# Two phases per layer with the gated values in DRAM, and the second matmul as seven products of blocks

## What was changed

Each layer becomes two phases over all nine blocks. Phase one makes the hidden values of all eight pairs of columns (16 chunks a block), gates them and stores them to a tensor in DRAM, 512 KB for each of 72 pairs of a block and its columns. Attention of the next batch lies between those chunks in the first seven blocks. Phase two loads the gated values pair by pair into three buffers, and does the second matmul as seven products as well: GpSimd makes three new sums out of the four blocks of a pair (and overwrites one) in four operations, ScalarE rounds the seven blocks to fp32r in one operation, VectorE takes the low parts in another, and TensorE runs 42 matmuls of 256 columns for a pair. The products accumulate over the eight pairs in eight PSUM banks, two sets of four; when a block is done VectorE puts the results together in five operations a set (finish_y), after a copy by ScalarE. w_out needs sums of blocks too, made by GpSimd. One SBUF area holds w_in or w_out of the layer, and the pairs of the next weights are loaded, summed, rounded and split as those of the last block are done with. The partial results in DRAM and their addition are gone.

```diff
-PASSES = 4
-HF = DF // 2
-NPAIR = NF // 2
-STEPS = PASSES * NB
+LAYERS = 2
+NP = DF // (2 * P)
+PAIRS = NB * NP
-CHUNKS = [("a", 0), ("a", 1), ("b", 0), ("b", 1), ("a", 2), ("a", 3), ("b", 2), ("b", 3)]
+CHUNKS = [(kind, 2 * g + i) for g in range(NP // 2) for kind in ("a", "b") for i in range(2)]
+PRODUCTS = [("P1", 0, 0, 2, 0), ("P7", 4, 4, 2, 1), ("P2", 2, 2, 0, 0), ("P6", 5, 5, 0, 1),
+            ("P4", 3, 6, 1, 0), ("P5", 1, 1, 1, 1), ("P3", 6, 3, 3, 0)]
+W_LAST_AT = {4: [0], 5: [1], 8: [2], 9: [3], 12: [4], 13: [5]}
+W_LAYER_TWO = {1: [2], 2: [3], 5: [4], 6: [5], 9: [6], 11: [7]}
...
+            def store_g(n):
+                s, p = divmod(n, NP)
+                layer, blk = divmod(s, NB)
+                if layer == 0:
+                    sp.wait_ge(silu_done, n + 1)
+                else:
+                    sp.wait_ge(swish_done, n - PAIRS + 1)
+                sp.dma_start(g_dram[layer, blk, p], g_raw[:, n % 3].rearrange("p a n -> p (a n)")).then_inc(g_stored[n % 3], 16)
+
+            def load_g(n):
+                r, p = divmod(n, NP)
+                layer, blk = divmod(r, NB)
+                if n >= 3:
+                    sp.wait_ge(g_split, n - 2)
+                else:
+                    sp.wait_ge(x_stored, 16 * STORED[TILES])
+                    sp.wait_ge(kv_pooled, HEADS)
+                sp.wait_ge(g_stored[n % 3], 16 * (n // 3 + 1))
+                sp.dma_start(g_in[:, n % 3, :4].rearrange("p a n -> p (a n)"), g_dram[layer, blk, p]).then_inc(g_loaded[n % 3], 16)
...
+            def add_g(n):
+                b11, b12, b21, b22, t3, t2, t4 = (g_in[:, n % 3, i] for i in range(7))
+                pool.wait_ge(g_loaded[n % 3], 16 * (n // 3 + 1))
+                nc.gpsimd.tensor_tensor(t3, b22, b12, ALU.subtract).then_inc(g_added, 1)
+                pool.wait_ge(g_added, 4 * n + 1)
+                nc.gpsimd.tensor_tensor(b12, b12, b11, ALU.subtract).then_inc(g_added, 1)
+                pool.wait_ge(g_added, 4 * n + 2)
+                nc.gpsimd.tensor_tensor(t2, b22, b12, ALU.subtract).then_inc(g_added, 1)
+                pool.wait_ge(g_added, 4 * n + 3)
+                nc.gpsimd.tensor_tensor(t4, b21, t2, ALU.subtract).then_inc(g_added, 1)
...
+            for layer in range(LAYERS):
+                for i in range(3):
+                    add_g(PAIRS * layer + i)
+                    sums(2 * layer + 1, 2 * i)
+                    if i < 2:
+                        sums(2 * layer + 1, 2 * i + 1)
+                sums(2 * layer + 1, 5)
+                add_g(PAIRS * layer + 3)
+                sums(2 * layer + 1, 6)
+                add_g(PAIRS * layer + 4)
+                sums(2 * layer + 1, 7)
+                for n in range(PAIRS * layer + 5, PAIRS * (layer + 1)):
+                    add_g(n)
...
-            def unit(s, j, f):
...
-                    nc.tensor.matmul(dst, w[0], g[0], start=f == 0, stop=False)
-                    nc.tensor.matmul(dst, w[0], g[1], start=False, stop=False)
-                    last = nc.tensor.matmul(dst, w[1], g[0], start=False, stop=f == NF - 1)
...
+            def second(r, p):
+                layer, blk = divmod(r, NB)
+                n = NP * r + p
+                if blk == 0:
+                    pe.wait_ge(w_split, NP * (2 * layer + 1) + p + 1)
+                pe.wait_ge(g_split, n + 1)
+                for i in range(2):
+                    if p == 0 and blk:
+                        pe.wait_ge(y_ready[i], r)
...
+                    for name, wb, gb, bank, half in PRODUCTS:
+                        dst = sets[layer][i][bank][:, half * HB:(half + 1) * HB]
+                        w = [t[:, p, wb * HB:(wb + 1) * HB] for t in (w_hi, w_lo)]
+                        g = [g_hl[:, n % 3, hl, gb * HB:(gb + 1) * HB] for hl in range(2)]
+                        (s_hi, s_lo), (m_hi, m_lo) = (g, w) if layer else (w, g)
+                        s_hi, s_lo = s_hi[:, i * P:(i + 1) * P], s_lo[:, i * P:(i + 1) * P]
+                        nc.tensor.matmul(dst, s_hi, m_hi, start=p == 0 and name in OPENS, stop=False, skip_group_check=True)
+                        nc.tensor.matmul(dst, s_hi, m_lo, start=False, stop=False, skip_group_check=True)
+                        done = nc.tensor.matmul(dst, s_lo, m_hi, start=False, stop=p == NP - 1, skip_group_check=True)
...
+            def round_g(n):
...
+                    wait_pair(act, n - 3)
+                nc.scalar.activation(g_hl[:, n % 3, 0], g_in[:, n % 3].rearrange("p a n -> p (a n)"), ACT.Copy).then_inc(g_rounded, 1)
...
+            def swish(n):
+                dve.wait_ge(relu_done, n - PAIRS + 1)
+                nc.vector.scalar_tensor_tensor(g_raw[:, n % 3], relu[:], 6.0, g_raw[:, n % 3], ALU.min, ALU.mult)\
+                    .then_inc(swish_done, 1)
...
+            def split_w(ph, p):
+                dve.wait_ge(w_rounded, NP * ph + p + 1)
+                nc.vector.tensor_tensor(w_lo[:, p], w_raw[:, p], w_hi[:, p].bitcast(fp32), ALU.subtract).then_inc(w_split, 1)
+
+            def split_g(n):
+                dve.wait_ge(g_rounded, n + 1)
+                nc.vector.tensor_tensor(g_hl[:, n % 3, 1], g_in[:, n % 3].rearrange("p a n -> p (a n)"),
+                                        g_hl[:, n % 3, 0].bitcast(fp32), ALU.subtract).then_inc(g_split, 1)
+
+            def finish_y(r, i):
...
+                nc.vector.scalar_tensor_tensor(y[:, 0:5:4], one, scale, y[:, 5].unsqueeze(1).to_broadcast([P, 2, HB]),
+                                               ALU.mult, ALU.add).then_inc(y_chain, 1)
...
+                nc.vector.scalar_tensor_tensor(y[:, c12], four[:, 0], scale, y[:, 4], ALU.mult, ALU.add).then_inc(y_ready[i], 1)
```

More of the change, by code:

```diff
@@ L97, in banks_of @@
 def banks_of(e):
-    kind, c, step_one = e[0], e[1] % CT, e[1] < 2 * CT
+    kind, c = e[0], e[1] % CT
     if kind == "kt":
         return (0,)
[L101 to L107, removed]
+    if kind in ("qt", "pv"):
+        return (6 + c % 2,)
+    return (0, 1) if kind in ("s", "pt") else ()
 def bank_uses():
-    counts, before, by_step = [0] * 8, {}, []
+    counts, before = [0] * 8, {}
     for s in range(FREE):
-        for place in range(END + 1):
+        for place in range(U):
             for e in events(s, place):
@@ L167, in direct @@
     at = b * S + c * P - to * BLK
-    count = min(ROWS[c], BLK - at)
-    return (at, 0, count) if to and count > 0 else None
-DIRECT = [direct(t) for t in range(TILES)]
+    count = max(0, min(ROWS[c], BLK - at))
+    return at, count
+SPANS = [spans(t) for t in range(TILES)]
+STORED = [0]
+for _t in range(TILES):
+    STORED.append(STORED[-1] + (1 if _t >= FIRST and SPANS[_t][1] < ROWS[_t % CT] else 0))
+PARTLY = [0]
+for _t in range(TILES):
+    PARTLY.append(PARTLY[-1] + (1 if _t >= FIRST and 0 < SPANS[_t][1] < ROWS[_t % CT] else 0))
+PRODUCTS = [("P1", 0, 0, 2, 0), ("P7", 4, 4, 2, 1), ("P2", 2, 2, 0, 0), ("P6", 5, 5, 0, 1),
+            ("P4", 3, 6, 1, 0), ("P5", 1, 1, 1, 1), ("P3", 6, 3, 3, 0)]
+OPENS = ("P1", "P2", "P4", "P3")
+CLOSES = ("P7", "P6", "P5", "P3")
 def build(nc, q, k, v, w_in1, w_out1, w_in2, w_out2, out):
@@ L277, in build @@
         x_loaded = sem("x_loaded")
-        part_loaded = sem("part_loaded")
-        x_first_stored = sem("x_first_stored")
+        g_loaded = [sem(f"g_loaded{i}") for i in range(3)]
+        g_stored = [sem(f"g_stored{i}") for i in range(3)]
         x_stored = sem("x_stored")
@@ L340, in build @@
         h_done = sem("h_done")
-        uh_done = sem("uh_done")
-        w1_last_summed = sem("w1_last_summed")
+        swish_done = sem("swish_done")
         g_split = sem("g_split")
-        xy_read = sem("xy_read")
-        acc_read = sem("acc_read")
+        y_chain = sem("y_chain")
+        y_ready = [sem(f"y_ready{i}") for i in range(2)]
         bank_read = [sem(f"bank_read{i}") for i in range(8)]
[L350 to L364, removed]
+        def weights_in(ph, p):
+            raw, sums = w_raw[:, p, :8 * P], w_raw[:, p, 8 * P:]
+            if ph % 2 == 0:
+                r = raw.rearrange("p (k n) -> p k n", k=NK)
+                s3, s2, s4 = (sums[:, i * 2 * P:(i + 1) * 2 * P].rearrange("p (c f) -> p c f", c=2) for i in range(3))
+                return (r[:, 0:2, 0:P], r[:, 0:2, P:], r[:, 2:4, 0:P], r[:, 2:4, P:]), (s3, s2, s4)
+            return tuple(raw[:, i * HB:(i + 1) * HB] for i in range(4)), tuple(sums[:, i * HB:(i + 1) * HB] for i in range(3))
@@ L469, in _ @@
             sp.dma_start(q_fifth[:ROWS[FIRST]], q_rows(FIRST)).then_inc(first_q_loaded[FIRST], 16)
-            load_w1(0, 2)
-            load_w1(0, 3)
-            for i in range(2):
-                load_w2(0, i)
+            load_w(0, 2)
+            load_w(0, 3)
             for i in range(2):
@@ L477, in _ @@
                 load_kv(i)
[L478 to L491 removed]
+            for p in range(4, NP):
+                load_w(0, p)
@@ L492, in _ @@
+            for s in range(NB):
+                last = s == NB - 1
+                if s:
```

(235 more changed lines are left out.)

814 lines of the change are left out of this document (267 added, 547 removed), and 5 rows, old and new, of the table PLAN_FIRST.

## The computation

```python
B, H, S, D = 8, 8, 576, 64
k_p = k.reshape(B, H, S // 8, 8, D).mean(axis=3)
v_p = v.reshape(B, H, S // 8, 8, D).mean(axis=3)
attn = softmax(q @ k_p.T / sqrt(D))
x = (attn @ v_p)                      # to (B * S, H * D) = (4608, 512)
h = x @ moe_w_in                      # (512, 2048)
x = (h * sigmoid(h)) @ moe_w_out      # (2048, 512)
h = x @ moe2_w_in
out = (h * clip(h + 3, 0, 6) / 6) @ moe2_w_out
```

## The kernel as it stood

| what | value |
|---|---|
| median of three runs | 1691.77 us (1689.41 to 1692.2) |
| span of the profiled execution | 1691.8 us |
| TensorE matmul busy | 1672.3 us, 99% |
| VectorE busy | 1051.9 us, 62% |
| ScalarE busy | 726.3 us, 43% |
| GpSimd busy | 336.8 us, 20% |
| DMA | 145.86 MB, mean 86 GB/s |
| mean granted TensorE clock | 0.994 |
| one matmul of the first product, 128x256 (L624 on xy) | mean 289 ns |
| one matmul of the second product, 128x512 (L709 in layer one, L715 in layer two) | mean 408 and 390 ns |

### Profiler output for the unedited kernel

How to read it: one execution, slowest core, us unless ns; L and a number is a source line. 1 busy time by engine, 2 the same in 40 slices (tenths; PEclk the granted TensorE clock), 3 DMA queues, 4 the chain that set the end, 5 groups by cost and what they waited for, 6 DMA issues and landing times. The chain is left out here.

```text
span 1691.8 us, 28004 instructions
## 1 busy us (share of the span) xinstructions
PE 1672.3 (99%) x11361; PEld 1504.0 (89%) x11361; DVE 1051.9 (62%) x1581; ACT 726.3 (43%) x1182; POOL 336.8 (20%) x431
## 2 busy tenths in 40 slices
PE   8899999999999999999999999999999999999999
PEld 7888988898899999999999899999999999999998
DVE  8856656755646755555557755555557866666664
ACT  4555555555544433333334433443344533333332
POOL 6755534643105300000005300000005300000000
PEclk9899999999999999999999999999999999999999
DMA  8343333443212322222223311111112422222221
GB/s 219 81 117 103 108 109 105 118 115 103 71 44 97 131 75 78 79 75 75 78 78 107 104 53 51 52 54 52 51 53 86 138 79 78 76 77 78 78 69 56
DMA packets 129024, 145.86 MB, mean 86 GB/s; under 512 B 47488, under 2 KB 73088, under 8 KB 128896
## 3 DMA queue, kind: packets, MB, share of 16 engines
q1 hardware_dynamic: 79152, 127.95, 23.1%
q10 hardware_dynamic: 49744, 16.13, 3.8%
HBM read 96.86 MB, written 47.19 MB: 85 GB/s over the span
## 5 line engine op out<-in xcount | busy, mean ns | idle before, releaser
L1240 DVE TENSOR_TENSOR g_lo<-g_raw,g_hi 128x1024 fp32r<-128x1024 f32 x144 | 188.7, 1313 | 11.6 <-ACT g_raw L932 11.6
L920 ACT COPY x_sum<-xy 128x256 f32<-128x256 f32 x144 | 52.6, 366 | 294.8 <-PE xy L626 294.8
L624 PE MATMUL xy<-xr_hi,w1r_hi 128*128 128x256 f32 x576 | 166.5, 289 | 6.6 <-DVE w1s_lo L1344 3.2
L1207 DVE TENSOR_TENSOR x_sum<-xy,x_sum 128x256 f32<-128x256 f32 x144 | 60.7, 421 | 171.0 <-ACT x_sum L920 171.0
L625 PE MATMUL xy<-xr_lo,w1r_hi 128*128 128x256 f32 x576 | 163.9, 285 | 0.0
L626 PE MATMUL xy<-xr_hi,w1r_lo 128*128 128x256 f32 x576 | 163.8, 284 | 0.0
L709 PE MATMUL acc<-g_hi,w_hi 128*128 128x512 f32 x400 | 163.2, 408 | 0.0
L1231 DVE TENSOR_TENSOR g_raw<-zw,x_sum 128x512 f32<-128x512 f32 x144 | 99.1, 689 | 96.4 <-PE zw L626 96.3
L710 PE MATMUL acc<-g_lo,w_hi 128*128 128x512 f32 x400 | 156.8, 392 | 0.0
L711 PE MATMUL acc<-g_hi,w_lo 128*128 128x512 f32 x400 | 156.6, 391 | 0.0
L529 POOL TENSOR_TENSOR w_sum<-w_raw 128x256 f32<-128x256 f32 x13 | 12.5, 962 | 707.4 <-DMA w_raw<-in_moe_w_in_dram 706.7
(11 more groups left out here) (216 smaller groups left out, 4855.3 us busy)
## 6 DMA issues: line engine op xcount, KB each, us to landing
partial<-y_stage SPq DMA_DIRECT2D x72, 256.0 KB, 2.0
y_part<-partial SPq DMA_DIRECT2D x18, 1024.0 KB, 6.0
x_raw<-first_layer_t SPq DMA_DIRECT2D x18, 1024.0 KB, 8.0
x_raw<-attended_t SPq DMA_DIRECT2D x10, 1024.0 KB, 8.1
first_layer_t<-y_stage SPq DMA_DIRECT2D x36, 256.0 KB, 2.0
out_dram<-y_stage SPq DMA_DIRECT2D x36, 256.0 KB, 2.0
w_raw<-in_moe_w_in_dram SPq DMA_DIRECT2D x16, 512.0 KB, 4.5
kv_stage<-in_v_dram SPq DMA_DIRECT2D x56, 144.0 KB
```

Source lines behind the costliest of these rows:

```text
L624: nc.tensor.matmul(dst, s_hi[i], m_hi[i], start=first and i == 0, stop=False, skip_group_check=True)
L1240: nc.vector.tensor_tensor(g_lo[:, p], g_raw[:, p % 2], g_hi[:, p].bitcast(fp32), ALU.subtract)\
```

## Timing with the edit

The kernel now needs 1.6% more time.

The kernel became slower by 1.6%: 1718.56 us median (1717.53 to 1721.06) against 1691.99 us, a ratio of 1.0159 with the interval 1.0145 to 1.0174. The prediction was 1,667 us, between 1,642 and 1,700.

A forecast was written before the change was run, and what follows sets the result against it. TensorE, busy 99% of the span, was taken as the bound. Its stream loses 60 us; waits of 49 us, partly overlapping, were taken as 35 given back, so 1,667 us, range 1,642 to 1,700.

The forecast's parts named there:

- the stream: TensorE's own matmuls, whole kernel: 3,456 of 512 columns (786 us) become 6,048 of 256 (726 us), losing 60 us.
- attention: Attention falling wholly between the first matmul's chunks, with more VectorE work in step one: 8 us given back.
- the full stream of phase two: Second phase: GpSimd needs about 5.0 us a pair against TensorE's 5.04, no slack; 10 us added for all pairs.
- the ends of blocks: Block ends, the result's chain of adds against the next block's bank: 4 us.
- The estimate of the contention itself: Second phase, each pair: GpSimd's sums 3.25 us alone plus 1.75 beside VectorE's split, about 5.0 us.
- The strongest rival of the prediction: Second phase: VectorE and GpSimd hinder each other more, 5.5 us a pair, 66 us, about 1,720 us; chance of slower 0.16.
- the first blocks of phase two: First block of each second phase: GpSimd also sums weight pairs 5 to 7; TensorE waits 6 us each, 12.
- layer two's first and last block of phase one: Six weight splits of 2.1 us beside about 33 us of VectorE work in 40.3 us: 10 us.
- changes of phase: Changes of phase and the kernel's tail, priced together: 5 us.

## Looking back

### Why the prediction was wrong

It said that TensorE's stream shortens by 60 us, that feeding it gives back 35, and that the kernel gets faster, 1,667 us. It took 1,718.6 us, 26.6 more than before. The main cause is the three places where one phase ends and the next begins. I call the last block of a phase and the first of the next a turn; the six blocks at the three turns take 78.7 us more than the 40.3 us that each block without attention takes elsewhere.

**Right: the stream.** Matmuls of 256 columns start 0.12 us apart in the second phase as in the first. A block's two phases take 80.6 us where its two steps took 83.9: 58 us in 18 blocks against the 60 forecast.

**Right: attention.** 8 us were put down for it; the seven blocks with attention take 8.3 us more than their shorter stream asks for. The size is right; that the waits come from VectorE, as the prediction had it, was not tested.

**Wrong in the harmless direction: the full stream of phase two.** 10 us were counted for GpSimd and VectorE hindering each other at every pair, and 4 for the ends of blocks. Both cost nothing, since the blocks between the turns take 40.3 us with TensorE without a gap. The estimate of the contention itself was good: a pair of gated blocks was to cost GpSimd 5.0 us of the 5.04 that TensorE takes. (The 1.72 us of its row were a sum beside a split of 1,024 elements; beside one of 1,792 a sum takes 2.40 us.) The changed kernel shows it in the timeline of GpSimd, with a split of VectorE (DVE) among the rows:

```profile
1502.10 0.74 POOL L523 TENSOR_TENSOR g_in<-g_in 128x256 f32<-128x256 f32 x1
1502.92 0.74 POOL L525 TENSOR_TENSOR g_in<-g_in 128x256 f32<-128x256 f32 x1
1503.74 0.74 POOL L527 TENSOR_TENSOR g_in<-g_in 128x256 f32<-128x256 f32 x1
1503.90 2.46 DVE L1279 TENSOR_TENSOR g_hl<-g_in,g_hl 128x1792 fp32r<-128x1792 f32 x1 [2.36 <-ACT g_hl L978]
1504.56 2.40 POOL L529 TENSOR_TENSOR g_in<-g_in 128x256 f32<-128x256 f32 x1
1506.92 0.74 POOL L523 TENSOR_TENSOR g_in<-g_in 128x256 f32<-128x256 f32 x1
```

From one first sum (L523) to the next are 4.82 us, 0.2 us under TensorE's 5.04. Pairs that meet no split take only 3.2 us, and over a whole block of layer one's phase two GpSimd was busy 32.4 of 40.3 us, so it kept up. The strongest rival of the prediction, pairs of 5.5 us throughout, came near the measured time with 1,720 us, but by luck, as its mechanism did not occur; its 66 us alone, on 1,692 less 60, would give 1,698.

**The step that failed: the turns between phases.** They were priced at 12 us for the first blocks of phase two, 10 for layer two's first and last block of phase one, and most of 5 for changes of phase, some 27 us. The first blocks of phase two took 33.3 us more than the full stream, layer two's first and last block of phase one 24.9, and layer one's last blocks of its two phases 20.5, together 78.7. This is the main cause of the measured outcome: without it the span would be 53 us shorter than before. In 55.9 of the 78.7 us TensorE has no matmul. Three things were missed.

First, the fixed order of ScalarE and VectorE. The prediction added up how busy these engines are and did not lay the moment at which a piece of work is asked for beside the moment at which its input is there. In layer two's last block of phase one, ScalarE comes to the rounding of the first pair of w_out while its load is still under way and GpSimd has not summed it, and stands there 7.3 us; what TensorE needs next is behind it, and TensorE waits 6.8 us. VectorE was not short of time, being busy 39.7 of this block's 57.8 us. The same happens at the end of layer one's phase two, where ScalarE stands 11.4 us ahead of the first rounding of the next w_in, which is placed before that of the next gated pair. ScalarE's timeline of the changed kernel:

```profile
906.07 1.70 ACT L978 ACTIVATE g_hl<-g_in 128x1792 fp32r<-128x1792 f32 x1 [8.01 <-POOL g_in L529]
919.16 1.70 ACT L963 ACTIVATE w_hi<-w_raw 128x1792 fp32r<-128x1792 f32 x1 [11.39 <-POOL w_raw L517]
```

With the same work placed later, and nothing left out, the two last blocks of phase one fell from 48.8 and 57.8 us to 40.6 and 45.2. The kernel fell only to 1,704.8 us. The work then crowds the first blocks of phase two (56.7 and 61.9 us instead of 55.3 and 58.2), and at the turn between the layers another wait took the place of the one that went: TensorE's waits for gated pairs fell from 9.1 to 1.9 us, but it waited 5.7 us for the last block's adds, which stood on VectorE behind splits. So order was shown to be the cause in the last blocks of phase one; between the layers the two blocks kept 17.9 of their 19.4 us.

Second, GpSimd's sums of the next weights, and what stands behind them. The prediction saw that GpSimd has no slack, and gave 6 us per layer for its sums of the last weight pairs. An engine that takes 4.8 of 5.04 us for most gated pairs catches up slowly. With the sums of the next weights replaced by one fill, the kernel took 1,689.3 us, 29 us less than with them, the largest effect of one edit: 17.3 us came back in the last blocks of phase one, where ScalarE waits for the sums, and 10.9 in the first blocks of phase two. With the later places as well, where the last blocks are held up less, leaving the sums out took 5.6 and 8.9 us from the two first blocks of phase two, which is the sums' own part there. With VectorE's splits of the next weights replaced by a fill the kernel took 1,704.4 us, 14 less, and with sums and splits both replaced 1,680.8.

Third, the clock. The prediction had no term for it. Around the turns the granted clock stands at half, 1.2 of 2.4 GHz, for 44.4 us in all, and each such stretch begins in a wait of TensorE or right behind one: one of 10.2 us at 920.9, in the wait from 918.4 to 925.8; one of 6.8 us at 1296.4, in the wait from 1291.5 to 1298.3. Of the 44.4 us, 10.1 lie in waits; in the rest 152 matmuls start 0.21 us apart instead of 0.12, which is about 14 us of the 78.7. The other 64 us are the waits, with some 3 us of small delays. The Trainium skill, page "TensorE: Matmul & The Clock Gate", section "Part 1: The HAM clock gate", has TensorE's clock gated in this way: lower after it has not been busy, full again after sustained work. The rows agree with the direction: blocks between the turns stand at 1.00, five of the six blocks at the turns at 0.88 to 0.96. The sixth stands at 1.00 although TensorE waits 7.4 us in it, so not every wait brings the clock down.

What stays open is the rest at the turns. With sums and splits of the next weights both left out, 36.2 us remain there, and with the work in later places and the sums left out 36.8. The trace of the latter names a part: GpSimd waits 6.8 us for the load of the fourth gated pair, which is issued behind the store of the last gated values. How much of the rest is this load, and how much the result's chain of adds and ScalarE's rounding, was not separated.

### What to carry to other kernels

A saving spread thinly over a full stream (here 3.2 us in a block of 80) is easily paid back at the few places where the stream changes over, so price each such place by laying out, engine by engine in program order, when each piece of work is asked for and when its input can be there. An engine that just keeps pace in the full stream, here GpSimd with 4.8 of 5.04 us for most pairs, should be given little else at a turn: with the later places, 13.6 and 19.1 us less work for it in the first blocks of phase two made these 5.6 and 8.9 us shorter. And count a wait of TensorE by more than its length: here 56 us without a matmul came with another 14 us by the clock.

### What the runs showed of the hardware

VectorE and GpSimd exclude each other on operations with both inputs in SBUF, almost completely: a GpSimd sum of 128x256 takes 0.74 us alone and 2.40 us when it begins under a VectorE split of 1,792 elements that takes 2.02 us alone; the split takes 2.4 to 2.6 us when it begins under a sum. VectorE's additions with an input in PSUM did not lengthen the sums: while ten of them ran at the end of a block (from 1507.2 to 1512.5 us), the sums took 0.74 or 0.75 us. The Trainium skill, page "SBUF — State Buffer", section "SBUF: two separate sides", says that the two engines share a pair of ports as an exclusive lock held for a whole instruction, and not as a split of bandwidth; these rows agree.

That an engine held up like this in most pairs cost nothing in the blocks between the turns was not expected: the contention adds 1.66 us to one sum in four, and the pair still takes 0.2 us less than TensorE's. A GpSimd fill of 128x768 took 0.74 us, as long as one sum of 128x256.
